# Moving the first network's limit to VectorE's PSUM read, its square and later key casts to ScalarE, and the clearing on GpSimd to a later place

## The chip, the cores and the metric

One core of a Trainium2 chip runs the whole program. Its engines are TensorE (PE in the profile), VectorE (DVE), ScalarE (ACT), GpSimd (POOL) and SyncE (SP), which issues most transfers. Each has its own queue of instructions and runs it in order; they wait for one another by semaphores. The metric is the device time of one execution in microseconds, lower is better, as the median of several runs.

## What is computed

Attention with a window of 128 keys and 4 sink keys for 2 batches, 8 heads, 768 positions and 64 channels, then two feed-forward networks on the 1536 tokens of 512 channels:

```python
keep = is_sink | in_window                     # key < 4, or 0 <= query - key < 128
scores = np.where(keep, scale * q @ k.T, -1e9)
a = exp(scores - max); a = a / (sum(a) + 1e-9); x = a @ v
h = x @ w_in                                   # 512 -> 2048
g = np.where(h >= 1, h, np.where(h <= -1, 0.0, (h + 1) ** 2 / 4))
x = g @ w_out                                  # 2048 -> 512
gate = 1 / (1 + exp(-(x @ w_gate))); val = x @ w_val   # 512 -> 1536
out = (gate * val) @ w_out2                    # 1536 -> 512
```

All in float32.

## The kernel before, in words

**Numbers in two parts.** Every float32 operand of a product is cut into a high part (a cast to fp32r) and a low part (the number minus its high part). A product is then three matmuls: high by high (L612), high by low (L613, L614). For weights ScalarE casts the high part (L990, five early ones VectorE at L861) and POOL subtracts (L1097); for the activated g it is ScalarE (L1008, `high_g`) and VectorE (L881, `low_g`).

**Tiles and stages.** The tokens are three tiles of 512. Attention of tile 0 runs alone. After that the networks run, and beside the first network of tile 0 the attention of tile 1, beside that of tile 1 the attention of tile 2. The first network of tile 2 and all of the second network have no attention beside them. Attention goes by jobs (a head and a run of query blocks) and within a job by units (128 queries): scores on PE (L635, L636), negated masked scores with their maximum on VectorE (`neg`, L800), exponential on ScalarE (`exp`, L940), from tile 1 on an overlay of two key blocks on POOL (L1088), a transpose on PE (`turn`, L650), the copy of the turned probabilities back to SBUF (`copy`, ScalarE at L949, for overlaid units VectorE at L809), the product with the values on PE (`weigh`, L668). For each job the queries are cut by ScalarE (L911) and POOL (L1059; the first two by VectorE, L764), the keys by VectorE (`high_k`, L759) and POOL (L1067). The sinks' columns are gathered (`gather`, L819), turned, cut (L962, L833) and weighed apart. At the end of a pair of heads VectorE adds 1e-9 to the row sums (L840), inverts them (L843), scales the result (`x_tokens`, L849), PE turns it (L704), and ScalarE and VectorE cut it (L977, L856).

**Order.** Every engine's instructions follow one list, `order.steps`, which the class `Order` writes. For attention, `attention` gives each stage of each unit a place: the unit's number times `pace` plus the offset in the table `ALONE` (pace 1) or `BESIDE` (pace 3.5). Beside a network a place passes with each `tick`, that is with each product of three matmuls. `activate` puts the first network's ScalarE step (`bend`) behind the up products of a chunk of 128 channels and `combine`, `high_g` and `low_g` 2, 3 and 4 places later; the down products follow two chunks behind. PE's banks are few beside a network: scores and turned probabilities share bank 2, so scores of a unit wait until the copy of the turned probabilities of an earlier one has been read out.

**The first network's activation before.** ScalarE reads the bank and writes max(0.5 h + 0.5, 0) to `half` (L999). VectorE limits this to 1 and squares it in one operation from SBUF to SBUF (L869), and then takes the maximum with the bank (L876, `g_full`).

**The start.** POOL makes constants and masks, clears `vsink` (L1033), makes `shares` (L1035 to L1039, which the overlaid copies use from tile 1 on), subtracts the first keys, and clears `pcut` and `vcut` (L1073, L1074, first used in tile 1). VectorE makes the masks (L771, L773, L775) and cuts the second half of the first queries (L764) behind them.

## Time and profile before

| | us |
|---|---|
| median of 3 runs | 699.6 (695.36 to 700.37) |
| the profiled execution | 699.86 |
| its span, first to last instruction | 698.1 |
| PE busy | 671.2 (96%) |
| DVE busy | 304.8 (44%) |
| ACT busy | 290.2 (42%) |
| POOL busy | 289.3 (41%) |

The span is what the trace shows; the 1.8 us beside it lie around the first and last instruction. Busy times of matmuls are modelled and overlap. Time at which an engine stands is named after what ended it (`<-`); that of an engine on which nobody waits costs nothing.

### The profile page before, as it was taken

The page shows a single profiled execution, that of the slowest core. Times are in us where ns is not written, and L with a number is a line of the kernel's source. Part 1 is how long each engine was busy: PE and PEld are TensorE (multiplying, and loading weights), DVE is VectorE, ACT ScalarE, POOL GpSimd, SP SyncE. Part 2 cuts the span into 40 slices and gives each one's busy share as a digit, 9 for nine tenths or more (in the row PEclk, how much of TensorE's full clock was granted, in tenths as well). Part 3 has the DMA queues.
Part 4 walks back from the last instruction along what each step waited for, and adds up shares of the span by engine and source line. Part 5 has one row for each costly group of instructions (what it writes and reads, how often), then busy time and mean ns, then how long its engine had stood idle before and what let it go on. Part 6 is the DMA issues. An engine that isn't in the chain of part 4 may idle for free.

```text
span 698.1 us, 9063 instructions
## 1 busy us (share of the span) xinstructions
PE 671.2 (96%) x3219; PEld 546.7 (78%) x3219; DVE 304.8 (44%) x618; ACT 290.2 (42%) x647; POOL 289.3 (41%) x266
## 2 busy tenths in 40 slices
PE   6997999998899998999999999999999999999998
PEld 4876878777687886878888888888888888888886
DVE  6757566674676667557455341111121111211111
ACT  4865455655544565445455451112321122321122
POOL 5676556673644776346687640002220002300021
PEclk9999999999999999999999999999999999999999
DMA  4563233444322221224454430002130002310011
GB/s 135 174 168 109 70 97 103 118 131 113 89 78 62 88 76 52 71 76 121 120 162 138 135 111 0 1 1 60 46 120 1 1 0 63 123 42 1 0 31 60
DMA packets 66846, 54.89 MB, mean 79 GB/s; under 512 B 4656, under 2 KB 54192, under 8 KB 66800
## 3 DMA queue, kind: packets, MB, share of 16 engines
q1 hardware_dynamic: 66112, 53.91, 26.9%
q8 instruction: 26, 0.43, 0.2%
q10 hardware_dynamic: 688, 0.39, 0.2%
q14 instruction: 20, 0.16, 0.1%
HBM read 54.81 MB, written 3.15 MB: 83 GB/s over the span
## 4 chain that ended last, share of the span: by engine, by line
PE 80%; DVE 9%; ACT 3%; DMA 3%; POOL 2%; issue 2%; DVEq 0%; ACTq 0%
PE bank L612 23%; PE bank L614 23%; PE bank L613 23%; PE bank L668 4%; DVE half_activated L869 2%; PE bank L635 2%; PE bank L650 2%; POOL weight_low_early L1097 1%; PE bank L636 1%; DVE g_full L876 1%; DMA weight_stage<-in_w_in 1%; POOL weight_low_late L1097 1%; PE bank L704 1%; DMA weight_stage<-in_w_gate 1%; DVE g_low L881 1%
## 5 line engine op out<-in xcount | busy, mean ns | idle before, releaser
L1097 POOL TENSOR_TENSOR weight_low_early<-weight_stage,weight_high_early 128x512 fp32r<-128x512 f32 x122 | 165.5, 1364 | 298.4 <-ACT weight_high_early L990 295.6
L876 DVE TENSOR_TENSOR g_full<-bank,half_activated 128x512 f32<-128x512 f32 x84 | 58.1, 691 | 206.3 <-PE bank L614 189.4
L612 PE MATMUL bank<-x_high,weight_high_early 128*128 128x512 f32 x324 | 131.9, 407 | 0.1
L614 PE MATMUL bank<-x_high,weight_low_early 128*128 128x512 f32 x324 | 128.2, 396 | 0.0
L613 PE MATMUL bank<-x_low,weight_high_early 128*128 128x512 f32 x324 | 127.9, 395 | 0.0
L1008 ACT CAST g_high<-g_full 128x512 fp32r<-128x512 f32 x84 | 52.1, 620 | 136.6 <-DVE g_full L876 135.3
L881 DVE TENSOR_TENSOR g_low<-g_full,g_high 128x512 fp32r<-128x512 f32 x84 | 69.4, 826 | 42.9 <-ACT g_high L1008 42.7
L990 ACT CAST weight_high_early<-weight_stage 128x512 fp32r<-128x512 f32 x117 | 70.4, 616 | 42.3 <-PE bank L614 19.0
L612 PE MATMUL bank<-g_high,weight_high_early 128*128 128x512 f32 x192 | 78.6, 409 | 0.0
L614 PE MATMUL bank<-g_high,weight_low_early 128*128 128x512 f32 x192 | 75.2, 391 | 0.0
L613 PE MATMUL bank<-g_low,weight_high_early 128*128 128x512 f32 x192 | 75.2, 391 | 0.0
L614 PEld LDWEIGHTS bank<-x_high,weight_low_early 128*128 128x128 f32 x324 | 61.7, 190 | 13.6
L612 PEld LDWEIGHTS bank<-x_high,weight_high_early 128*128 128x128 f32 x324 | 62.0, 191 | 11.1 <-POOL weight_low_early L1097 0.9
L613 PEld LDWEIGHTS bank<-x_low,weight_high_early 128*128 128x128 f32 x324 | 61.9, 191 | 10.3
L940 ACT ACTIVATE prob<-neg_scores,neg_max 128x260 f32<-128x260 f32 (+1 forms) x96 | 47.4, 494 | 43.1 <-DVE neg_max L800 42.6
L869 DVE SCALAR_TENSOR_TENSOR half_activated<-half_activated 128x512 f32<-128x512 f32 x48 | 46.3, 965 | 37.2 <-ACT half_activated L999 36.9
L1002 ACT ACTIVATE half_activated<-bank 128x512 f32<-128x512 f32 x36 | 21.5, 598 | 98.6 <-PE bank L614 98.6
L613 PE MATMUL bank<-x_low,weight_high_late 128*128 128x512 f32 x156 | 61.7, 395 | 0.0
L614 PE MATMUL bank<-x_high,weight_low_late 128*128 128x512 f32 x156 | 61.6, 395 | 0.0
L612 PE MATMUL bank<-x_high,weight_high_late 128*128 128x512 f32 x156 | 61.6, 395 | 0.0
L668 PEld LDWEIGHTS bank<-values,probT 128*128 128x128 f32 x352 | 51.9, 193 | 10.4 <-issue 3.0
L668 PE MATMUL bank<-values,probT 128*128 128x64 f32 x352 | 51.9, 267 | 1.3 <-ACT probT L949 0.8
(102 smaller groups left out, 1041.8 us busy)
## 6 DMA issues: line engine op xcount, KB each, us to landing
weight_stage<-in_w_mid SPq DMA_DIRECT2D x42, 256.0 KB, 2.8
weight_stage<-in_w_in SPq DMA_DIRECT2D x40, 256.0 KB, 2.8
weight_stage<-in_w_out SPq DMA_DIRECT2D x22, 256.0 KB, 2.7
weight_stage<-in_w_gate SPq DMA_DIRECT2D x18, 256.0 KB, 2.8
weight_stage<-in_w_val SPq DMA_DIRECT2D x18, 256.0 KB, 2.9
out<-out_stage SPq DMA_DIRECT2D x12, 256.0 KB, 2.1
k_raw<-in_kT SPq DMA_DIRECT2D x16, 165.0 KB, 3.1
q_raw<-in_qT SPq DMA_DIRECT2D x15, 128.0 KB, 3.2
```

The lines of the kernel that those rows point to most:

```text
L612: ten.matmul(dst, lhs[0], rhs[0], start=first, stop=False)
L613: ten.matmul(dst, lhs[0], rhs[1], start=False, stop=False)
L614: return ten.matmul(dst, lhs[1], rhs[0], start=False, stop=last)
L668: done = ten.matmul(o[:, place * P + h * HD:place * P + (h + 1) * HD], probT[:, u % PTN, c * P:(c + 1) * P], values[:, pair % VALUES, base ...
L869: vec.scalar_tensor_tensor(out=half[:, i, :], in0=half[:, i, :], scalar=1.0, in1=half[:, i, :], op0=ALU.min, op1=ALU.mult).then_inc(sem["s ...
L876: vec.tensor_tensor(gfull[:, i, :], bk[:, :], half[:, i, :], ALU.max if net == 0 else ALU.mult).then_inc(sem["s_full"], 1)
L881: vec.tensor_tensor(gl[:, g % GDEPTH, :], gfull[:, g % 2, :], gh[:, g % GDEPTH, :].bitcast(F32), ALU.subtract).then_inc(sem["s_g_low"], 1)
L940: sca.activation(prob[:, i, n, cols], negS[:, u % 4, cols], ACT.Exp, bias=nmax[:, i, n:n + 1], scale=-1.0, accum_out=rsum[:, pair % 2, pla ...
L990: sca.copy(slot_high[slot], wstage[:, n % STAGES, :]).then_inc(sem["s_weight_high_scalar"], 1)
L1002: sca.activation(half[:, i, :], bk[:, :], ACT.Sigmoid).then_inc(sem["s_half"], 1)
L1008: sca.copy(gh[:, g % GDEPTH, :], gfull[:, g % 2, :]).then_inc(sem["s_g_high"], 1)
L1097: gps.tensor_tensor(slot_low[slot], wstage[:, n % STAGES, :], slot_high[slot].bitcast(F32), ALU.subtract).then_inc(sem["s_weight_low"], 1)
```

## The change

**Activation of the first network.** A new step `limit` on VectorE reads the bank and writes min(max(h, -1), 1) to `half`. ScalarE's `bend` then waits for it and takes (0.5 c + 0.5) squared from `half` to `half`, with the function Square. VectorE's L869 is gone, the maximum with the bank stays. The second network's steps are as before.

**Work that changes engine.** The 24 key casts (`high_k`) and 16 gathers of tiles 1 and 2 go from VectorE to ScalarE. The 12 additions of 1e-9 to the row sums (new step `sum`) go to ScalarE too, for all tiles.

**Clearing.** The clearing of `pcut` and `vcut` moves from POOL's start to place 13 of tile 0's attention, the making of `shares` to place 15.

**Places.** Both tables have new numbers, of which the diff shows a line each. `combine`, `high_g` and `low_g` of tiles 0 and 1 of the first network stand at 1.8, 3 and 5.4 places (as whole places 2, 3 and 6), all the others at 0, 3.6 and 6.

```diff
--- before.py
+++ after.py
@@ -24,13 +24,17 @@
-ALONE = dict(scores=0, neg=.5, exp=1, high_q=.1, high_k=.1, low_q=.6, low_k=.6, load=1, gather=1.9, turn_sinks=3.2, copy_sinks=3.5, weigh_sinks=4.3, turn=2.1, copy=2.5,
...
-BESIDE = dict(scores=0, neg=0.3, exp=1.2, high_q=1.1, high_k=-1.5, low_q=0.95, low_k=1.75, load=5.2, gather=4.2, turn_sinks=5.8, copy_sinks=7.5,
+ALONE = dict(sum=3.6, scores=0, neg=0.5, exp=1, high_q=0.1, high_k=0.2, low_q=0.6, low_k=0.6, load=1.4, gather=1.9, turn_sinks=2.2, copy_sinks=3.5,
...
+BESIDE = dict(sum=2, scores=0, neg=0.3, exp=1.2, high_q=0.5, high_k=-1.5, low_q=-1.85, low_k=1.55, load=6.2, gather=5.2, turn_sinks=5.8,
...
+LATER_ZEROS, LATER_SHARES = 13, 15
+PLACES_0 = dict(combine=1.8, high_g=3, low_g=5.4)
+PLACES_1 = dict(combine=0, high_g=3.6, low_g=6)
@@ -318,6 +322,7 @@
...
             if last and j == geo.jobs_of(t, kc)[-1]:
+                place(at, "sum", pair)
                 place(at, "norm", pair)
@@ -368,6 +373,8 @@
...
         self.have("combine", g - 2)
+        if net == 0:
+            self.put("limit", g, net, t, f)
         self.put("bend", g, net, t, f)
@@ -379,7 +386,9 @@
...
 
-        for places, action in ((2, combine), (3, lambda: self.put("high_g", g)), (4, lambda: self.put("low_g", g))):
+        at = PLACES_0 if net == 0 and t < 2 else PLACES_1
+        for places, action in ((at["combine"], combine), (at["high_g"], lambda: self.put("high_g", g)),
+                               (at["low_g"], lambda: self.put("low_g", g))):
             self.due.append((self.place + places, action))
@@ -415,6 +424,8 @@
...
         early.append((.5, 1, lambda: self.add("later_masks")))
+        early.append((LATER_ZEROS, 6, lambda: self.add("zero")))
+        early.append((LATER_SHARES, 6, lambda: self.add("shares")))
         for n, at in enumerate(FIRST_STAGES):
@@ -783,7 +794,7 @@
...
-                elif kind == "high_k":
+                elif kind == "high_k" and geo.job(at[0])[2] == 0:
@@ -809,7 +820,7 @@
...
-                elif kind == "gather":
+                elif kind == "gather" and geo.job(at[0])[2] == 0:
@@ -836,9 +847,6 @@
...
                     i, u = pair % 2, geo.last_unit(geo.jobs_of(*divmod(pair, KC))[-1])
-                    own.wait_ge("s_exp", u + 1)
-                    vec.tensor_scalar(rinv[:, i, :, :], rsum[:, i, :, :], 1e-9, None,
-                                      ALU.add).then_inc(sem["s_inverse"], 1)
                     own.wait_ge("s_inverse", 2 * pair + 1)
@@ -860,16 +868,19 @@
...
                                     wstage[:, n % STAGES, :]).then_inc(sem["s_weight_high_vector"], 1)
+                elif kind == "limit":
+                    g, net, t, f = at
+                    bk = bank[order.bank[("up", net, t, f, "in")]]
+                    own.wait_ge("s_up", order.up_no[(net, t, f, "in")])
+                    if g >= 2:
+                        own.wait_ge("s_full", g - 1)
+                    vec.tensor_scalar(half[:, g % 2, :], bk[:, :], -1.0, 1.0, ALU.max, ALU.min).then_inc(sem["s_limited"], 1)
                 elif kind == "combine":
...
                     own.wait_ge("s_half", g + 1)
-                    if net == 0:
-                        vec.scalar_tensor_tensor(out=half[:, i, :], in0=half[:, i, :], scalar=1.0, in1=half[:, i, :],
-                                                 op0=ALU.min, op1=ALU.mult).then_inc(sem["s_square"], 1)
-                        own.wait_ge("s_square", g + 1)
-                    else:
+                    if net == 1:
                         own.wait_ge("s_up", order.up_no[(net, t, f, "val")])
@@ -915,6 +926,13 @@
...
 
+            def later_k(j):
+                i, (_, _, k1, k2) = j % 2, geo.cuts_of(j)[0]
+                own.wait_ge(*landed("k", 32, j, 0))
+                own.wait_ge("s_qk", geo.last_unit(j - 2) + 1)
+                own.wait_ge("s_high_k", geo.cut_before(j))
+                sca.copy(khigh[:, i, k1:k2], kraw[:, j % RAWS, k1:k2]).then_inc(sem["s_high_k"], 1)
+
             high_q(0, 0)
@@ -924,6 +942,25 @@
...
                     high_q(*at)
+                elif kind == "high_k" and geo.job(at[0])[2] >= 1:
+                    later_k(*at)
+                elif kind == "gather" and geo.job(at[0])[2] >= 1:
+                    j, = at
+                    s, hb, t, b, qbs, k0 = geo.job(j)
+                    pair, h, sinks = geo.pair_of(j), hb % geo.per, geo.outside(qbs)
+                    own.wait_ge("s_exp", geo.last_unit(j) + 1)
+                    own.wait_ge("s_sinks_turned", pair - 1)
+                    own.wait_ge("s_gather", geo.with_sinks(j) - 1)
+                    sca.copy(psink[:, pair % 2, 0:len(sinks) * geo.per * SINKS].rearrange(
+                        "p (n h s) -> p n h s", h=geo.per, s=SINKS)[:, :, h, :],
+                             prob[:, j % 2, sinks[0]:len(qbs), SINK]).then_inc(sem["s_gather"], 1)
+                elif kind == "sum":
+                    pair, = at
+                    i, u = pair % 2, geo.last_unit(geo.jobs_of(*divmod(pair, KC))[-1])
+                    own.wait_ge("s_exp", u + 1)
+                    if pair >= 2:
+                        own.wait_ge("s_norm", pair - 1)
+                    sca.activation(rinv[:, i, :, :], rsum[:, i, :, :], ACT.Copy, bias=1e-9).then_inc(sem["s_inverse"], 1)
                 elif kind == "exp":
@@ -957,7 +994,7 @@
...
                     else:
-                        own.wait_ge("s_zeroed", 4)
+                        own.wait_ge("s_zeroed", 3)
                         for row in (2 * ROWS, 0):
@@ -992,13 +1029,13 @@
...
                     bk = bank[order.bank[("up", net, t, f, which)]]
-                    own.wait_ge("s_up", order.up_no[(net, t, f, which)])
-                    if g >= 2:
-                        own.wait_ge("s_full", g - 1)
                     if net == 0:
-                        sca.activation(half[:, i, :], bk[:, :], ACT.Relu, bias=one_half[:, 0:1],
+                        own.wait_ge("s_limited", g + 1)
+                        sca.activation(half[:, i, :], half[:, i, :], ACT.Square, bias=one_half[:, 0:1],
                                        scale=0.5).then_inc(sem["s_half"], 1)
                     else:
+                        own.wait_ge("s_up", order.up_no[(net, t, f, which)])
+                        own.wait_ge("s_full", g - 1)
                         sca.activation(half[:, i, :], bk[:, :], ACT.Sigmoid).then_inc(sem["s_half"], 1)
@@ -1032,14 +1069,7 @@
...
 
-            gps.memset(shares[:], 1.0).then_inc(sem["s_zeroed"], 1)
-            own.wait_ge("s_zeroed", 2)
-            gps.affine_select(out=shares[:, 0, :], in_=shares[:, 0, :], compare_op=ALU.is_gt, fill=0.0, base=0,
-                              pattern=[[-1, P]], channel_multiplier=1).then_inc(sem["s_shares"], 1)
-            gps.affine_select(out=shares[:, 1, :], in_=shares[:, 1, :], compare_op=ALU.is_ge, fill=0.0, base=0,
-                              pattern=[[1, P]], channel_multiplier=-1).then_inc(sem["s_shares"], 1)
-
-            lows, queries, overlays = [0], [0], [0]
+            lows, queries, overlays, zeroed = [0], [0], [0], [1]
 
@@ -1048,7 +1078,9 @@
...
 
-                own.wait_ge("s_zeroed", 1)
+                own.wait_ge("s_zeroed", zeroed[0])
+                if zeroed[0] == 4:
+                    own.wait_ge("s_shares", 2)
                 if j or n:
@@ -1070,14 +1102,27 @@
...
             low_k(0, 1)
-            gps.memset(pcut[:].bitcast(F32), 0.0).then_inc(sem["s_zeroed"], 1)
-            gps.memset(vcut[:].bitcast(F32), 0.0).then_inc(sem["s_zeroed"], 1)
             for step in order.steps:
...
                     low_k(*at)
+                elif kind == "zero":
+                    own.wait_ge("s_low_q", queries[0])
+                    gps.memset(pcut[:].bitcast(F32), 0.0).then_inc(sem["s_zeroed"], 1)
+                    gps.memset(vcut[:].bitcast(F32), 0.0).then_inc(sem["s_zeroed"], 1)
+                    zeroed[0] = 3
+                elif kind == "shares":
+
+                    own.wait_ge("s_low_q", queries[0])
+                    gps.memset(shares[:], 1.0).then_inc(sem["s_zeroed"], 1)
+                    own.wait_ge("s_zeroed", 4)
+                    gps.affine_select(out=shares[:, 0, :], in_=shares[:, 0, :], compare_op=ALU.is_gt, fill=0.0, base=0,
+                                      pattern=[[-1, P]], channel_multiplier=1).then_inc(sem["s_shares"], 1)
+                    gps.affine_select(out=shares[:, 1, :], in_=shares[:, 1, :], compare_op=ALU.is_ge, fill=0.0, base=0,
+                                      pattern=[[1, P]], channel_multiplier=-1).then_inc(sem["s_shares"], 1)
+                    zeroed[0] = 4
                 elif kind == "overlay":
```

VectorE's queue at the start of tile 1's attention beside tile 0's network, before (the first two scores of tile 1, L800, and the first three chunks of the network):

```order
164 L856 TENSOR_TENSOR x_low<-bank,x_high 128x512
165 L759 CAST k_high<-k_raw 128x396
166 L800 ISA neg_scores,neg_max<-bank,bias_rest 128x260
...
168 L869 SCALAR_TENSOR_TENSOR half_activated<-half_activated 128x512
169 L876 TENSOR_TENSOR g_full<-bank,half_activated 128x512
170 L800 ISA neg_scores,neg_max<-bank,bias_rest 128x260
...
172 L881 TENSOR_TENSOR g_low<-g_full,g_high 128x512
173 L869 SCALAR_TENSOR_TENSOR half_activated<-half_activated 128x512
174 L876 TENSOR_TENSOR g_full<-bank,half_activated 128x512
175 L881 TENSOR_TENSOR g_low<-g_full,g_high 128x512
176 L809 TENSOR_TENSOR probT<-bank,share_of_columns 128x256
```

The same place in the changed kernel (L877 is `limit`, L820 the copy of the turned probabilities):

```order
159 L864 TENSOR_TENSOR x_low<-bank,x_high 128x512
160 L811 ISA neg_scores,neg_max<-bank,bias_rest 128x260
...
162 L877 TENSOR_SCALAR half_activated<-bank 128x512 x2
163 L887 TENSOR_TENSOR g_full<-bank,half_activated 128x512
164 L811 ISA neg_scores,neg_max<-bank,bias_rest 128x260
...
166 L820 TENSOR_TENSOR probT<-bank,share_of_columns 128x256
167 L877 TENSOR_SCALAR half_activated<-bank 128x512
168 L892 TENSOR_TENSOR g_low<-g_full,g_high 128x512
169 L887 TENSOR_TENSOR g_full<-bank,half_activated 128x512
170 L892 TENSOR_TENSOR g_low<-g_full,g_high 128x512
```

The first copy of turned probabilities stood behind two L869, two L876 and two `low_g`; now it stands behind two limits and one L887, and the key cast is gone from in front.

ScalarE's queue at that place, before and then in the changed kernel (there L934 is the key cast, L1034 the square, L977 the exponential):

```order
105 L999 ACTIVATE half_activated<-bank,one_half 128x512
106 L911 CAST q_cut<-q_raw 64x256
107 L940 ACTIVATE prob,row_sum<-neg_scores,neg_max 128x260
108 L999 ACTIVATE half_activated<-bank,one_half 128x512
109 L990 CAST weight_high_early<-weight_stage 128x512
```

```order
110 L934 CAST k_high<-k_raw 128x396
111 L922 CAST q_cut<-q_raw 64x256
112 L1034 ACTIVATE half_activated<-half_activated,one_half 128x512
113 L977 ACTIVATE prob,row_sum<-neg_scores,neg_max 128x260
114 L1034 ACTIVATE half_activated<-half_activated,one_half 128x512
```

The key cast stands in front of the query cut, and the square, which waits for VectorE, in front of the exponential.

POOL's queue behind its first rows, before and then in the changed kernel:

```order
23 L1067 TENSOR_TENSOR k_low<-k_raw,k_high 128x264
24 L1073 MEMSET prob_sinkT_cut 96x256
25 L1074 MEMSET values_sink_cut 96x2048
26 L1067 TENSOR_TENSOR k_low<-k_raw,k_high 128x528
27 L1059 TENSOR_TENSOR q_cut<-q_raw,q_cut 64x512
```

```order
26 L1091 TENSOR_TENSOR q_cut<-q_raw,q_cut 64x512
27 L1099 TENSOR_TENSOR k_low<-k_raw,k_high 128x528
28 L1113 MEMSET prob_sinkT_cut 96x256
29 L1114 MEMSET values_sink_cut 96x2048
30 L1119 MEMSET share_of_columns 128x256
31 L1121 AFFINE_SELECT share_of_columns<-share_of_columns 128x128
32 L1123 AFFINE_SELECT share_of_columns<-share_of_columns 128x128
33 L1091 TENSOR_TENSOR q_cut<-q_raw,q_cut 64x512
```

The two memsets stood behind the second key subtraction of 264 columns; now they stand with the making of `shares` behind the fourth one of 528 columns, ahead of the query cut of the next job.

## Rows read from the trace of the kernel before

**Rows 1.** Page, part 1: busy us, share of the span, instructions of each engine

```profile
PE 671.2 (96%) x3219; PEld 546.7 (78%) x3219; DVE 304.8 (44%) x618; ACT 290.2 (42%) x647; POOL 289.3 (41%) x266
```

**Rows 2.** Stretches: us, busy (instructions) of PE, PEld, DVE, ACT, POOL, clock, DMA, GB/s

```profile
0.00:17.40 17.40, 11.79 (x53) 7.67 (x54) 10.87 (x35) 8.04 (x24) 10.42 (x20) 0.90 0.50 135
...
17.40:52.30 34.90, 33.84 (x238) 29.08 (x237) 22.68 (x85) 27.74 (x97) 24.70 (x20) 0.95 0.60 171
52.30:192.30 140.00, 127.53 (x665) 102.38 (x663) 89.05 (x197) 78.04 (x195) 83.48 (x84) 0.99 0.37 104
192.30:310.00 117.70, 113.38 (x594) 93.15 (x594) 75.09 (x168) 59.62 (x137) 63.66 (x64) 0.99 0.25 72
310.00:375.00 65.00, 64.89 (x287) 53.44 (x286) 38.76 (x40) 35.87 (x62) 47.05 (x34) 1.00 0.46 133
375.00:698.10 323.10, 319.76 (x1392) 260.99 (x1390) 68.34 (x95) 80.90 (x137) 60.04 (x46) 1.00 0.16 46
...
66.00:69.40 3.40, 3.40 (x12) 2.92 (x11) 2.01 (x6) 2.38 (x6) 2.65 (x5) 0.50 0.47 138
192.30:195.70 3.40, 3.40 (x10) 2.83 (x10) 3.12 (x5) 1.46 (x4) 2.31 (x3) 0.50 0.26 77
```

**Rows 3.** Waits of PE: line, whom it waited for: us in total, times, longest

```profile
PE bank L635 <- DVE probT L809: 6.5, 5, 3.9
PE bank L704 <- DVE x_tokens L849: 4.0, 6, 1.2
PE bank L650 <- DVE neg_max L800: 3.0, 5, 1.6
PE bank L635 <- DVE q_cut L764: 2.8, 1, 2.8
PE bank L635 <- DVE prob_sinkT_cut L833: 1.7, 7, 0.2
...
PE bank L668 <- ACT probT L949: 0.8, 2, 0.5
```

**Rows 4.** Timeline, 59 to 65 us: start, us, engine, line, tiles, [idle before]

```profile
60.17 1.76 DVE L869 SCALAR_TENSOR_TENSOR half_activated<-half_activated 128x512 f32<-128x512 f32 x1
...
59.65 1.73 POOL L1097 TENSOR_TENSOR weight_low_early<-weight_stage,weight_high_early 128x512 fp32r<-128x512 f32 x1
...
64.51 0.36 PE L635 MATMUL bank<-k_high,q_cut 128*128 128x260 f32 x1 [3.86 <-DVE probT L809]
```

**Rows 5.** Groups of DVE, 50 to 310 us: busy us, mean ns, idle before

```profile
L869 DVE SCALAR_TENSOR_TENSOR half_activated<-half_activated 128x512 f32<-128x512 f32 x32 | 29.0, 907 | 11.6 <-ACT half_activated L999 11.4
...
L876 DVE TENSOR_TENSOR g_full<-bank,half_activated 128x512 f32<-128x512 f32 x32 | 22.1, 691 | 1.1
...
L759 DVE CAST k_high<-k_raw 128x264 fp32r<-128x264 f32 (+2 forms) x23 | 16.0, 697 | 0.0
L819 DVE COPY prob_sink<-prob 128x8 f32<-128x8 f32 (+1 forms) x16 | 7.6, 476 | 0.1
...
L840 DVE TENSOR_SCALAR row_inverse<-row_sum 128x8 f32<-128x8 f32 x8 | 5.3, 664 | 0.7 <-ACT prob L940 0.7
```

**Rows 6.** Timeline of DVE and POOL at the start and near 27 us

```profile
6.78 2.84 DVE L773 TENSOR_SCALAR key_below_n_sink<-key_position,limits_float 128x128 f32<-128x128 f32 x1
...
6.80 0.75 POOL L1067 TENSOR_TENSOR k_low<-k_raw,k_high 128x264 fp32r<-128x264 f32 x1 [0.66 <-ACT k_high L916]
...
7.73 1.80 POOL L1074 MEMSET values_sink_cut<- 96x2048 f32 x1
...
27.46 0.43 DVE L759 CAST k_high<-k_raw 128x528 fp32r<-128x528 f32 x1
...
29.19 1.27 POOL L1059 TENSOR_TENSOR q_cut<-q_raw,q_cut 64x512 fp32r<-64x512 f32 x1 [2.09 <-ACT q_cut L911]
```

**Rows 7.** Groups of ACT by form, whole span: busy us, mean ns

```profile
L999 ACT ACTIVATE half_activated<-bank,one_half 128x512 f32<-128x512 f32 x48 | 32.9, 685 | 26.5 <-PE bank L614 26.2
...
L911 ACT CAST q_cut<-q_raw 64x512 fp32r<-64x512 f32 x15 | 9.2, 611 | 0.0
```

8 lines of the change are left out of this document (4 added, 4 removed).

## Prediction

> **What bounds the kernel now.** I read the page first: TensorE (PE) is busy for 671.2 us of the 698.1 us span [rows 1]. So only the other 26.9 us, and time at a lower clock, can be won. Next comes the table of stretches [rows 2]. Span minus PE busy leaves 5.6 us idle in the first 17.4 us, 1.1 us in the rest of the attention that runs alone (to 52.3 us), 12.5 us beside tile 0's network (to 192.3 us), 4.3 us beside tile 1's (to 310 us), 0.1 us while late weights are cut (to 375 us), and 3.3 us in all the rest, nearly all of it after the last product. From 310 us on nothing is to be had. The stretch from 52.3 to 310 us holds 16.8 us of waiting.
>
> The list of PE's waits says for whom [rows 3]: VectorE (DVE) ends nearly all of them, with the turned probabilities (L809, 6.5 us), the normalised tokens (L849, 4.0), the negated scores (L800, 3.0), the first query cut (L764, 2.8) and the cut sink probabilities (L833, 1.7).
>
> The largest wait shows the pattern [rows 4]. PE stands 3.86 us before the scores at 64.51 us, because scores and turned probabilities share bank 2 and DVE's copy L809 has not emptied it. Ahead of that copy in DVE's queue is the L869 that began at 60.17 and took 1.76 us, and it overlaps a POOL subtraction that began at 59.65 and took 1.73 us. In the list of groups between 50 and 310 us [rows 5] L869 has a mean of 907 ns, L876 on as many elements, but out of PSUM, one of 691, the copy L819 with at most 16 columns one of 476 and L840, with 8, one of 664. The last two are too long for their size; POOL is busy beside them.
>
> Twice in this stretch the granted clock also falls to 0.5 for 3.4 us, at 66.0 and 192.3 us, each right after PE had stood still [rows 2]. 3.4 us at 1.2 instead of 2.4 GHz does the work of 1.7 us, so each fall costs 1.7 us.
>
> **The change, part by part.** *Start.* DVE's L773, on 128 columns, began at 6.78, took 2.84 us and ended at 9.62, with POOL's clearing of vcut (L1074, 7.73 to 9.53) beside it; the query cut L764, for which PE waits 2.8 us, is queued behind it [rows 6, 3]. With the clearing gone from there, POOL's run ends with the key subtraction ahead of it, at 7.55 us (6.80 and 0.75). I take L773 to end at 7.6: **-2.0 us**.
>
> *Later clearing.* The two memsets and the shares now stand on POOL behind the fourth 528-column key subtraction. Behind that one POOL stood for 2.09 us until the query cut at 29.19 [rows 6]. The moved work is at least the 1.80 us of L1074, with its four small companions about 3.0 us, so the next cut comes about 0.9 us late. And DVE casts keys at 27.46 (L759), inside that run (it would begin at 27.1), with the next score reductions queued behind it. If the cast waits as L773 did, 2 us come back; if it slips in between, nothing does. I take **+1.7 us**, nearer to L773 as the nearest row, bounds 0 and +3.0. The Trainium skill's "SBUF — State Buffer" (on which operations take the shared port pair) says a cast in the two-port mode is blocked fully by the GpSimd operation that began first, for its whole length. By that rule alone this term would be +2.0 and the start would gain nothing; L773's 2.84 us agrees.
>
> *DVE's relief from 52.3 to 310 us.* L869 (32 in this stretch, 29.0 us) is replaced by a limit that reads PSUM. The trace has no such tensor_scalar; the nearest row is L876 at 0.69 us, so 22.1 us: 6.9 less. The key casts (16.0 us for 23 of the 24 that move), the gathers (7.6) and the sums (5.3) leave DVE [rows 5]. Together 35.8 of the 164.1 us that DVE is busy in the two stretches [rows 2], and above all the operations that a POOL operation stretches. In the order, at tile 1's start, the copy of the turned probabilities also stands ahead of both low_g and of the third limit instead of behind them. Behind the first two limits, an activation and two reductions it would be done by about 60 us, so of the 3.9 us I leave 0.5.
>
> For the rest I go by cause. Of x_tokens' 4.0 us, whose chain had L840 in it, 1.0 stays. Of L800's 3.0, 1.5 stays. Of L809's other 2.6, 1.0 stays. The 1.7 on L833, whose chain goes through ScalarE's copies and stays as it is, stays whole. That removes 3.4 + 3.0 + 1.5 + 1.6 = 9.5, and about 0.5 of smaller waits: **-10.0 us** of 16.8. The bounds are 0 (the relief only makes DVE idle longer) and -14.3 (all but L833's and ScalarE's own).
>
> *Clock.* Of the two falls I take one to go, since the one at 66.0 follows the 3.86 us wait: **-1.7 us**, bounds 0 and -3.4.
>
> *ScalarE's load.* It takes on 24 key casts, 16 gathers and 12 sums. L911 casts 512 columns in 0.61 us [rows 7], and the moved casts have 264, 396 or 660, eight of each, so about 0.6 us on the mean and 14 us; the gathers and the sums together are some 5 us more, if each costs 0.2. ScalarE goes from 137.7 to about 157 of 257.7 us, 61% [rows 2], so no bound. Square should cost what L999 does, 0.69 us [rows 7]. The Trainium skill's "VectorE: DVE Perf Modes" (on the TRN2 errata) gives a ScalarE operation from SBUF 52 cycles more than one from PSUM; as an estimate from that page Square costs 0.04 us more, 2 us over the 48 and on ScalarE only.
>
> But the change adds a wait. ScalarE's square now waits for DVE's limit, so for 0.69 us after the up product ScalarE stands, with queries' and keys' casts and exponentials queued behind, for which PE's next transposes wait. Then DVE's combine waits for the square. What hides it is distance: an exponential stands 1.2 places into a unit and its transpose 5, 3.8 places of three products (0.23 us each, 323.1 us for 1392 in [rows 2]), 2.6 us. Without that cover 32 times 0.69 are 22 us. I charge **+2.0 us** (three such waits exposed), with the bounds 0 and +22.
>
> *From 310 us on* PE has 0.1 us of idle time and the late weights come through ScalarE and POOL. The limit is done while ScalarE casts weights, and L869's SBUF operation beside POOL is gone. I cost it at nothing. If ScalarE's added wait reached the weights, each would cost PE up to 0.69 us.
>
> *Sum:* -2.0 + 1.7 - 10.0 - 1.7 + 2.0 = -10.0 us. Against the profiled execution's own 699.86 us (span 698.1) that is 689.9; the median of the three runs, 699.6, is only 0.3 below it. **Forecast: 690 us**, own range 686 to 694.
>
> **The rivals.** *(A) Nearly every wait goes.* The reordering could have hit more than the one place I followed. Then it is -2.0 + 0.5 - 14.3 - 3.4 = -19.2: about 681 us. For it: almost all waits end with DVE. Against it: L833's waits and those at the tile's edge remain, where four x_low copies stand together on DVE.
>
> *(B) The relief mostly isn't where PE waits.* DVE was idle for over a third of this stretch already (164.1 of 257.7 us busy), so only its position at each wait counts. If just the 3.4 us at 64.5 and two more go, the start nets nothing and ScalarE takes 2, it is 699.9 - 3.4 - 2 + 2: about 696 us, within 1%. The same holds if the clearing costs the full 3.0.
>
> *(C) Slower: the two engines wait in turn.* Each of the 32 activations of tiles 0 and 1 holds ScalarE for the limit and DVE for the square. If the cover of 2.6 us is used up by the casts added in front of the exponentials, each exposed one costs 0.69 us. The gains above are 12 us net of the clearing; it turns where more than 17 of 32 are exposed, and all 32 give 699.9 - 12 + 22 = about 710 us. Against it: PE's largest wait for ScalarE is the 0.8 us on L949 [rows 3], and the load stays at 61%.
>
> **How the numbers follow.** The forecast has 0.57, (B) 0.27, (A) 0.09, (C) 0.07. The range of 8 in 10 runs from 684 (most of A left out) to 699 (C and the tail of B left out). A measurement of this kernel tells about 1% from no change, which is 692.6 and 706.6 us. Of the forecast's own chance about 0.50 lies under 692.6, with A 0.59. B and the forecast's upper end give 0.35, C above 706.6 and a little more 0.06.
>
> **What would show it.** In the changed profile: L773's successor takes under 1 us and PE's first score wait is about 0.8 us instead of 2.8; a POOL memset of 1.8 us near 26 us with a stretched key cast beside it; the limit has a steady 0.69 us with no spread; DVE busy falls from 304.8 by about 40 us, ScalarE's rises by about 20; the wait at 64.5 us is under 1 us and one clock fall is missing; PE idle from 52 to 300 us is 6 to 8 us. The forecast is wrong if waits of PE on ScalarE's exponentials or on the limit's bank grow beyond 3 us, or if PE waits for weights after 300 us.

## Result and profile after

| | before | changed |
|---|---|---|
| median of the runs, us | 697.59 (4 runs, 695.36 to 700.37) | 688.29 (4 runs, 687.36 to 690.24) |
| profiled execution (span) | 699.86 (698.1) | 688.69 (687.0) |

The ratio is 0.987, with a 95% interval from 0.9843 to 0.9896: faster by 1.3%. The lines of the page's part 1 and of the table of stretches that answer to [rows 1] and [rows 2] (same stretches; the work in them has moved to the left):

```profile
PE 668.2 (97%) x3218; PEld 544.7 (79%) x3219; DVE 261.0 (38%) x566; ACT 303.7 (44%) x699; POOL 282.1 (41%) x266
```

```profile
0.00:17.40 17.40, 14.02 (x75) 9.22 (x77) 10.06 (x43) 10.34 (x32) 8.76 (x15) 1.00 0.51 136
17.40:52.30 34.90, 33.51 (x233) 28.05 (x231) 22.17 (x73) 28.43 (x98) 28.48 (x26) 1.00 0.65 178
52.30:192.30 140.00, 131.68 (x684) 106.86 (x683) 74.50 (x178) 87.33 (x231) 81.97 (x88) 0.98 0.38 106
192.30:310.00 117.70, 115.98 (x608) 96.02 (x607) 65.75 (x151) 68.01 (x157) 66.30 (x66) 1.00 0.27 77
310.00:375.00 65.00, 64.44 (x284) 52.81 (x283) 28.50 (x37) 34.66 (x58) 43.14 (x33) 1.00 0.49 140
```

VectorE is down by 43.8 us, ScalarE up by 13.5, and TensorE's idle time from 52.3 to 310 us went from 16.8 us to 8.3 + 1.7 = 10.0. Over the whole span its idle time fell by 8.1 us (26.9 to 18.8) and its busy time by 3.0; the second is about what two falls of the clock fewer give back (below). The list of PE's waits from 50 to 310 us, against [rows 3]:

```profile
PE bank L661 <- DVE neg_max L811: 3.8, 4, 1.9
PE bank L646 <- DVE prob_sinkT_cut L844: 1.8, 7, 0.4
PE bank L646 <- DVE probT L820: 1.1, 2, 0.6
PE bank L715 <- DVE x_tokens L857: 0.8, 1, 0.8
PE bank L679 <- ACT probT L986: 0.8, 2, 0.5
```

Turned probabilities fell from 6.5 to 1.1 us and x_tokens from 4.0 to 0.8; the maxima rose from 3.0 to 3.8. The largest wait still stands a little behind product 13 (see the landmarks below), at half the size and for another result. The timeline from 58 to 62 us answers to [rows 4]: two g_low and two g_full stand in VectorE's queue ahead of the maximum.

```profile
59.33 0.69 DVE L892 TENSOR_TENSOR g_low<-g_full,g_high 128x512 fp32r<-128x512 f32 x1 [0.69 <-ACT g_high L1045]
...
59.94 0.68 DVE L887 TENSOR_TENSOR g_full<-bank,half_activated 128x512 f32<-128x512 f32 x1
...
60.54 0.42 DVE L811 CUSTOM_DVE_ANT_0 neg_scores<-bank,bias_rest 128x260 f32<-128x260 f32 x1
...
61.11 0.33 PE L661 MATMUL bank<-identity,prob 128*128 128x128 f32 x1 [1.88 <-DVE neg_max L811]
```

A landmark for both traces is the start of each network product's high part (L612 before, L623 after, 816 in each). It tells where the 11.1 us between the two spans lie:

| up to the start of | before, us | changed, us | gained in this piece |
|---|---|---|---|
| product 1 | 48.71 | 46.72 | 2.0 |
| product 13 | 59.79 | 56.36 | 1.4 |
| product 321 | 352.62 | 340.83 | 8.4 |
| product 816 | 693.92 | 682.75 | -0.6 |

The piece with the 8.4 us holds 6.8 us less of idle time. The loss of 0.6 us at the end is for the most part one new wait of PE, 0.56 us for POOL's weight_low (L1142) at 363.45.

**The clock has to be kept apart.** Before, the granted clock fell to 0.5 for 3.4 us at 11.4, 48.9, 66.0 and 192.3 us; in the changed kernel twice, at 61.2 (right behind the 1.88 us wait) and at 163.6 (with waits of 0.46 and 0.84 us close to it):

```profile
61.20:64.70 3.50, 3.50 (x11) 2.83 (x12) 1.68 (x4) 1.91 (x6) 3.42 (x5) 0.51 0.52 151
163.60:167.10 3.50, 3.49 (x11) 2.92 (x12) 1.29 (x2) 0.99 (x2) 0.00 (x0) 0.51 0.28 67
```

But the number of falls is not a property of the program. Over the 70 runs of the kernel before that went with the experiments, the mean granted clock lay between 0.989 and 0.998, and the time with it: the 27 runs at 0.997 or more have a mean of 695.9 us, the 9 at 0.990 or less one of 699.6. So beside the median I give each kernel's mean time less what the clock took, that is less span x (1 - granted clock), called **net** below. Before: 697.1 on the mean, 3.5 for the clock, net 693.6. Changed: 688.5, 2.9, net 685.6. The net gain is 8.0 us. The net is a help for comparison only: between the two groups of runs above it overcorrects, as the clock's share differs by some 5 us and the times by 3.8. The net values of the table below have standard errors of 0.1 to 0.6 us.

### The profile page after: what moved, and what is told of

Its sections match the earlier page's. It is cut to its first block, busy times and chain, and to the rows that moved or that the text cites. A ratio compares the mean times of both kernels' runs of the same rounds, so it can differ in the third digit from the quotient of the medians.

```text
span 687.0 us, 9190 instructions
## 1 busy us (share of the span) xinstructions
PE 668.2 (97%) x3218; PEld 544.7 (79%) x3219; DVE 261.0 (38%) x566; ACT 303.7 (44%) x699; POOL 282.1 (41%) x266
## 4 chain that ended last, share of the span: by engine, by line
PE 85%; DVE 4%; ACT 3%; DMA 3%; issue 2%; POOL 2%; DVEq 0%; ACTq 0%
PE bank L623 25%; PE bank L625 24%; PE bank L624 24%; PE bank L679 4%; PE bank L646 2%; PE bank L661 2%; PE bank L647 1%; DMA weight_stage<-in_w_in 1%; DVE half_activated L877 1%; POOL weight_low_early L1142 1%; POOL weight_low_late L1142 1%; DMA weight_stage<-in_w_gate 1%; PE bank L715 1%; ACT weight_high_early L1027 1%; ACT half_activated L1034 1%
## 5 line engine op out<-in xcount | busy, mean ns | idle before, releaser
L1142 POOL TENSOR_TENSOR weight_low_early<-weight_stage,weight_high_early 128x512 fp32r<-128x512 f32 x122 | 160.1, 1319 | 295.3 <-ACT weight_high_early L1027 293.3
L887 DVE TENSOR_TENSOR g_full<-bank,half_activated 128x512 f32<-128x512 f32 x84 | 58.0, 691 | 246.4 <-PE bank L625 192.2
L623 PE MATMUL bank<-x_high,weight_high_early 128*128 128x512 f32 x324 | 130.7, 403 | 0.6 <-POOL weight_low_early L1142 0.6
L625 PE MATMUL bank<-x_high,weight_low_early 128*128 128x512 f32 x324 | 126.8, 391 | 0.0
L892 DVE TENSOR_TENSOR g_low<-g_full,g_high 128x512 fp32r<-128x512 f32 x84 | 68.0, 810 | 44.6 <-ACT g_high L1045 44.5
L623 PE MATMUL bank<-g_high,weight_high_early 128*128 128x512 f32 x192 | 79.4, 414 | 0.0
L623 PEld LDWEIGHTS bank<-x_high,weight_high_early 128*128 128x128 f32 x324 | 61.2, 189 | 11.6 <-POOL weight_low_early L1142 1.6
L624 PEld LDWEIGHTS bank<-x_low,weight_high_early 128*128 128x128 f32 x324 | 61.2, 189 | 10.1
L623 PE MATMUL bank<-x_high,weight_high_late 128*128 128x512 f32 x156 | 61.6, 395 | 0.0
L1034 ACT ACTIVATE half_activated<-half_activated,one_half 128x512 f32<-128x512 f32 x48 | 34.7, 723 | 56.5 <-DVE half_activated L877 56.4
L977 ACT ACTIVATE prob<-neg_scores,neg_max 128x260 f32<-128x260 f32 (+1 forms) x96 | 47.2, 492 | 27.9 <-DVE neg_max L811 27.4
```

Source lines behind the costliest of these rows:

```text
L623: ten.matmul(dst, lhs[0], rhs[0], start=first, stop=False)
L624: ten.matmul(dst, lhs[0], rhs[1], start=False, stop=False)
L625: return ten.matmul(dst, lhs[1], rhs[0], start=False, stop=last)
L887: vec.tensor_tensor(gfull[:, i, :], bk[:, :], half[:, i, :], ALU.max if net == 0 else ALU.mult).then_inc(sem["s_full"], 1)
L892: vec.tensor_tensor(gl[:, g % GDEPTH, :], gfull[:, g % 2, :], gh[:, g % GDEPTH, :].bitcast(F32), ALU.subtract).then_inc(sem["s_g_low"], 1)
L977: sca.activation(prob[:, i, n, cols], negS[:, u % 4, cols], ACT.Exp, bias=nmax[:, i, n:n + 1], scale=-1.0, accum_out=rsum[:, pair % 2, pla ...
```

## Experiments

Twelve kernels ran. E1, E3, E5, E7 and E12 start from the kernel before, the others from the changed one. Ratios are to the kernel before on the same chip.

| | edit | median (runs) | ratio, 95% | net |
|---|---|---|---|---|
| before | | 696.7 (70) | 1 | 693.6 |
| E1 | + late clearing | 696.70 (12) | 0.9999 [0.9982, 1.0015] | 694.0 |
| E12 | + clearing behind the first mask | 696.50 (12) | 0.9996 [0.9980, 1.0013] | 693.5 |
| E3 | + limit and square | 700.29 (12) | 1.0039 [1.0021, 1.0056] | 697.3 |
| E5 | + moved casts, gathers, sums | 695.43 (10) | 0.9981 [0.9967, 0.9996] | 690.4 |
| E7 | + new places | 697.91 (10) | 1.0017 [0.9998, 1.0037] | 694.9 |
| changed | | 688.29 (4) | 0.9870 [0.9843, 0.9896] | 685.6 |
| E2 | early clearing | 690.24 (6) | 0.9900 [0.9872, 0.9928] | 686.1 |
| E4 | old activation | 693.48 (8) | 0.9947 [0.9930, 0.9965] | 688.8 |
| E6 | old places | 693.98 (10) | 0.9949 [0.9929, 0.9969] | 691.1 |
| E11 | casts and gathers back on VectorE | 692.92 (7) | 0.9932 [0.9909, 0.9956] | 690.2 |
| E9 | limit twice | 706.35 (4) | 1.0136 [1.0105, 1.0166] | 703.7 |
| E10 | clearing in pieces | 689.99 (6) | 0.9890 [0.9862, 0.9918] | 685.6 |
| E13 | E10 + earlier maximum | 688.15 (6) | 0.9874 [0.9850, 0.9898] | 687.3 |

E4 and E5 spend 2.1 us outside the span, the others 1.7 to 1.8, so 0.4 us of their times isn't in the work that the traces show.

### The start and the clearing: E1, E2, E12, E10

**E1.** The kernel before with step kinds "zero" and "shares" as in the change's diff, and nothing else:

```diff
+        early.append((LATER_ZEROS, 6, lambda: self.add("zero")))
+        early.append((LATER_SHARES, 6, lambda: self.add("shares")))
...
-            gps.memset(pcut[:].bitcast(F32), 0.0).then_inc(sem["s_zeroed"], 1)
-            gps.memset(vcut[:].bitcast(F32), 0.0).then_inc(sem["s_zeroed"], 1)
...
```

> The kernel before, with only the clearing of vcut and pcut and the shares moved from POOL's start to places 13 and 15. Theory (start): L773's 2.84 us beside POOL's 1.80 us memset is what makes PE's first score wait 2.8 us, so the first products start about 2.0 us earlier as soon as the memset is gone, whatever else stays. The memset then stands near 26 us with a stretched key cast beside it, which gives back 0 to 1 us. Expected: first network product 1.0 to 2.0 us earlier than in the kernel before, time 697.0 to 698.8 where the kernel before has 699.9; the 3.86 us wait at 64.5 us unchanged. Rival (the start's gain comes from the new places of the casts, such as high_k and load in the table for the stretch alone): the first score wait stays at 2.8 us and nothing is won. Rival (full blocking later): 2 us are won at the start and 2 to 3 us are lost near 27 us, time unchanged or 1 us longer.

Measured: 696.70 us, no difference, although its trace has what the theory wanted: L773's successor at 0.28 us, the first product at 46.98 us, a key cast of 2.16 us beside the memset, and the wait of 3.86 us as before. The expectation had measured its gain against the one profile of 699.86. **E2** is the reverse, the changed kernel with the clearing and the shares back at POOL's start.

> The changed kernel, with only the clearing and the shares moved back to POOL's start. Theory (start): the first score wait returns to about 2.8 us and everything is 1.0 to 2.0 us later from the first network product to the end, about 690 us against 688.7 of the changed kernel; the stretched key cast at 25 us and the wait of 0.9 us for the sink probabilities go. Rival (new places carry the start's gain): the time stays at 688.7 or falls below it, since the later clearing then only costs its 0.9 us.

Measured: 690.24 us, net 0.5 above the changed kernel, with a standard error of 0.7; the intervals overlap. The number is the theory's, the mechanism isn't: PE's longest wait for the query cut was 0.7 us, not 2.8, and the first product started at 46.69 us, not later than the changed kernel's 46.72. In E3's trace it started at 46.98. Both have the clearing at the start, so the 48.71 us of the kernel before isn't what its program gives each time. Four kernels with the same operations at this point as the one before show it: E5, E3, E7 and E2. The timelines of DVE and POOL there, against [rows 6]; first E5:

```profile
6.73 0.74 POOL L1091 TENSOR_TENSOR k_low<-k_raw,k_high 128x264 fp32r<-128x264 f32 x1 [0.71 <-ACT k_high L914]
6.78 2.76 DVE L774 TENSOR_SCALAR key_below_n_sink<-key_position,limits_float 128x128 f32<-128x128 f32 x1
```

E3:

```profile
6.74 0.75 POOL L1072 TENSOR_TENSOR k_low<-k_raw,k_high 128x264 fp32r<-128x264 f32 x1 [0.49 <-ACT k_high L921]
6.77 0.79 DVE L775 TENSOR_SCALAR key_below_n_sink<-key_position,limits_float 128x128 f32<-128x128 f32 x1
```

E2:

```profile
6.78 0.28 DVE L782 TENSOR_SCALAR key_below_n_sink<-key_position,limits_float 128x128 f32<-128x128 f32 x1
...
6.82 0.85 POOL L1102 TENSOR_TENSOR k_low<-k_raw,k_high 128x264 fp32r<-128x264 f32 x1 [0.61 <-ACT k_high L925]
```

The same operation, started within 20 ns of the same point, takes 2.76, 0.79 and 0.28 us (2.84 before, 0.76 in E7). By its ends, it either goes first (E2), or gets in after POOL's subtraction (E3 at 7.56 us, where the subtraction ends at 7.49), or waits for all three POOL operations that stand back to back (before at 9.62, where the memset ends at 9.53). The profile of the kernel before had caught the long case, with a fall of the clock behind it.

**E12** keeps the clearing at the start and takes that case away:

```diff
             low_k(0, 1)
+            own.wait_ge("s_mask", 1)
             gps.memset(pcut[:].bitcast(F32), 0.0).then_inc(sem["s_zeroed"], 1)
```

> The kernel before, with POOL's clearing still at the start, but only after VectorE has made the first mask (one wait on a semaphore ahead of the two clearings). Theory (L773's 2.84 us is an accident of the order in which VectorE and POOL begin: in the profiles taken so far the operation took 2.84, 2.76, 0.79 and 0.76 us in four kernels with the same start): L773's successor takes under 0.85 us, PE's first wait for the query cut is below 1 us, and the times lose their upper part: no run of twelve above 699.0, a median 0.5 to 1.0 us below that of the kernel before. Rival (something else in the start delays it): a wait of 2 us or more for the first query cut remains in the profile.

Its trace:

```profile
6.78 0.28 DVE L773 TENSOR_SCALAR key_below_n_sink<-key_position,limits_float 128x128 f32<-128x128 f32 x1
```

PE's first wait for the query cut is 0.7 us instead of 2.8, and the first product starts at 47.37, which is 1.3 us earlier than in the profile before and 0.4 later than in E3. The median stays (696.50 against 696.55 in that series) and one run reached 699.15. So the mechanism in the trace was as expected and its worth was not. Of the five profiles with this start and no gate, three don't have the long case, and there the added wait may cost a little; that it does is not shown.

**E10** cuts the late clearing into pieces:

```diff
-LATER_ZEROS, LATER_SHARES = 13, 15
+LATER_ZEROS, LATER_SHARES = (4.7, 8.7, 12.7, 16.7), 20.7
...
```

> The changed kernel, with the late clearing of vcut cut into four pieces of a quarter (about 0.45 us each) at places 4.7, 8.7, 12.7 and 16.7, pcut's with the first, and the shares at 20.7. Theory (a VectorE operation that meets a POOL operation waits at most for its end): the key cast of 1.94 us at 24.87 falls to under 1.2 us, the 0.9 us wait of PE for the sink probabilities at 27.28 goes, and the time is 0.5 to 1.0 us lower, 687.3 to 687.8. Rival (the wait at 27.28 comes from the order of the copies): nothing changes.

In the changed kernel the key cast beside the memset, and what PE then waited for:

```profile
24.46 1.81 POOL L1114 MEMSET values_sink_cut<- 96x2048 f32 x1
...
24.87 1.94 DVE L770 CAST k_high<-k_raw 128x528 fp32r<-128x528 f32 x1
...
27.28 0.28 PE L691 MATMUL bank<-identity,prob_sink 128*16 128x128 f32 x1 [0.94 <-DVE prob_sink L830]
```

In E10:

```profile
24.33 0.53 POOL L1118 MEMSET values_sink_cut<- 96x512 f32 x1
...
25.00 0.43 DVE L771 CAST k_high<-k_raw 128x528 fp32r<-128x528 f32 x1
```

The cast fell to 0.43 us, PE's wait for the sink probabilities at 27.28 to 0.2, and the first product came 0.4 us earlier. The time didn't fall: 689.99, the same net of 685.6. In that trace the 0.4 us had shrunk to 0.1 by product 321, and then PE waited 1.4 us for weight_low, where the changed kernel has 0.6: by product 385 it was 0.8 us behind. The expected gain was too small to be seen, and it was given back.

### Which part brings the gain: E3, E5, E7, E4, E6, E11

**E3.** The kernel before with the new activation alone:

```diff
+        if net == 0:
+            self.put("limit", g, net, t, f)
...
+                    vec.tensor_scalar(half[:, g % 2, :], bk[:, :], -1.0, 1.0, ALU.max, ALU.min).then_inc(sem["s_limited"], 1)
...
+                        sca.activation(half[:, i, :], half[:, i, :], ACT.Square, bias=one_half[:, 0:1],
...
```

> The kernel before, with only the activation of tile 0's and 1's first network done the new way: VectorE limits from PSUM, ScalarE squares, the in-place operation L869 (0.91 us on the mean, up to 1.76 beside POOL) is gone. Theory (DVE's slow operation ahead of what PE waits for): this part alone removes a good part of the 3.86 us wait at 64.5 us (limit 0.69 instead of L869's 1.76, twice ahead of the copy L809) and its clock fall of 1.7 us, and 1 to 3 us elsewhere: 694 to 697 us where the kernel before has 699.9. Rival (ScalarE's added wait of 0.69 us per activation takes it back): 699 to 702 us, with new waits of PE for ScalarE's exponentials. Rival (the new places make the gain): 699 to 700 us, the wait at 64.5 us stays above 3 us.

Measured: 700.29, slower than before by 0.2 to 0.6%, net by 3.7 us. This is the time that the rival on ScalarE's added wait named. PE's waits from 50 to 310 us in E3:

```profile
PE bank L706 <- DVE x_tokens L851: 5.3, 6, 1.9
PE bank L637 <- DVE probT L811: 4.0, 4, 2.2
PE bank L637 <- DVE prob_sinkT_cut L835: 2.2, 7, 0.8
PE bank L652 <- DVE neg_max L802: 2.0, 5, 0.7
PE bank L670 <- DVE x_low L858: 1.3, 1, 1.3
PE bank L652 <- POOL prob L1093: 1.2, 2, 0.7
```

The wait for the turned probabilities did fall from 3.9 to 2.2 us and those for the maxima by 1.0, as the theory had it, but x_tokens, x_low, the sink probabilities and POOL's overlay took more than that. The waits for ScalarE's exponentials that this rival wanted don't stand there: what comes late goes through VectorE. VectorE now waits 17.6 us for the square (26 times) in the middle of its queue, where before it waited 11.4 us (8 times) for ScalarE's step. That this is the cause is not shown, since the changed kernel has nearly the same wait (16.7 us, 24 times, below) and gains.

**E5.** The kernel before with later_k, the gathers and the sums on ScalarE, at the old places:

```diff
-                elif kind == "high_k":
+                elif kind == "high_k" and geo.job(at[0])[2] == 0:
...
+                elif kind == "high_k" and geo.job(at[0])[2] >= 1:
+                    later_k(*at)
...
```

> The kernel before, with only the work moved to ScalarE: the later tiles' key casts and gathers and the sums, all at the old places. Theory (relief: about 27 us of SBUF-only work that POOL stretches leave VectorE): a good part of the gain appears with this alone, 692 to 695 us where the kernel before has a median of 697.5, and PE's waits from 50 to 310 us fall from 16.8 us to 12 to 14, mostly those for x_tokens (4.0) and neg_max (3.0). Rival (the new places and the moved work need each other, as the limit did): 697 to 699 us. Rival (ScalarE in the way of exponentials): above 699 us.

Measured: 695.43, 0.4 above the theory's range, where the kernel before had 696.32 in that series; the clock took 5.0 us of it, and net it is 3.2 below the kernel before. PE's idle time from 52.3 to 310 us fell to 10.5 + 3.0 = 13.6 us, as the theory had it; x_tokens went from 4.0 to 1.8 us, the wait at the turned probabilities stayed:

```profile
PE bank L636 <- DVE probT L810: 6.3, 6, 3.7
PE bank L705 <- DVE x_tokens L847: 1.8, 2, 1.0
```

**E7.** The kernel before with both tables and PLACES_0 and PLACES_1 of the change:

```diff
-        for places, action in ((2, combine), (3, lambda: self.put("high_g", g)), (4, lambda: self.put("low_g", g))):
+        at = PLACES_0 if net == 0 and t < 2 else PLACES_1
+        for places, action in ((at["combine"], combine), (at["high_g"], lambda: self.put("high_g", g)),
...
```

> The kernel before, with only the new places (tables, and combine, high_g, low_g placed as in the changed kernel). Theory (places and relief need each other): 694 to 697 us where the kernel before has a median of 697.5. Rival (places carry everything): 690 us or less. Rival (places tuned for the lighter VectorE do harm on the heavier one): above 698 us, with longer waits for neg_max than 3.0 us in all.

Measured: 697.91, between the theory's range and the last rival's; net 1.3 above before, and PE's waits for the maxima at 7.5 us instead of 3.0:

```profile
PE bank L655 <- DVE neg_max L805: 7.5, 6, 3.8
```

By themselves the places do, if anything, harm, as that rival had it, and the theory's small gain isn't there.

Now the same three the other way round, out of the changed kernel. **E4** takes out the limit and the square:

```diff
-                    vec.tensor_scalar(half[:, g % 2, :], bk[:, :], -1.0, 1.0, ALU.max, ALU.min).then_inc(sem["s_limited"], 1)
...
+                        vec.scalar_tensor_tensor(out=half[:, i, :], in0=half[:, i, :], scalar=1.0, in1=half[:, i, :],
+                                                 op0=ALU.min, op1=ALU.mult).then_inc(sem["s_square"], 1)
```

> The changed kernel, with the first network's activation as before (ScalarE's Relu from PSUM, VectorE's minimum and square in place in SBUF). Theory (DVE's slow operation): the in-place operation is back with 0.9 us on the mean and up to 1.8 beside POOL; PE's waits from 52 to 310 us rise from 10.0 us by 2 to 5 us, and a third clock fall (1.7 us) may return: 691 to 695 us. Rival (new places make the gain and the activation is neutral): 688 to 690 us. Rival (ScalarE's added wait costs more than VectorE's relief brings): under 688 us.

**E6** has the old tables and combine, high_g and low_g at 2, 3 and 4 again:

```diff
-PLACES_0 = dict(combine=1.8, high_g=3, low_g=5.4)
...
+PLACES_0 = dict(combine=2, high_g=3, low_g=4)
...
```

> The changed kernel, with the places of the kernel before (both tables and combine, high_g, low_g at 2, 3, 4); limit, moved casts and late clearing stay. Theory (the places only let the limit pay, which alone cost 2.8 us on the old ones): 693 to 696 us, so the places are worth 5 to 7 us in the changed kernel. Rival (the relief does it all and the places are trimming): 689 to 691 us. Rival (places carry everything): 697 us or more, and the 2 to 4 us wait for the turned probabilities near 60 us returns.

**E11** has the later key casts and the gathers on VectorE again; the sums stay on ScalarE, so it takes out less than E5 puts in:

```diff
-                elif kind == "high_k" and geo.job(at[0])[2] == 0:
+                elif kind == "high_k":
...
-                elif kind == "gather" and geo.job(at[0])[2] == 0:
+                elif kind == "gather":
```

> The changed kernel, with the later tiles' key casts and gathers back on VectorE (16 + 8 us of its work; the sums stay on ScalarE). Theory (relief): PE's waits from 50 to 310 us rise from 10.0 us by 3 to 5, time 691 to 693.5 us against 688.3. Rival (the casts' engine doesn't matter since the places do it): 688 to 689.5 us. Rival (ScalarE is now the tight engine beside the network, since its square waits for the limit, 45 us in all): below 688 us.

Measured: 693.48, 693.98 and 692.92, all inside the ranges of the theories. Taking out the limit, the places or the moved work costs 5.2, 5.7 and 4.6 us of median, or 3.2, 5.5 and 4.6 net. Put in alone, the limit lost 3.7 us net and the places 1.3, and the moved work gained 3.2. In E6 a wait of 2.2 us for the turned probabilities at 60.23 is back; in E4 and E11 the waits for the maxima are 7.2 and 4.9 us. So the gain is not a sum of parts. Alone they add up to a net loss of 1.8 us, together to a gain of 8. The eight nets side by side show how the parts depend on each other (the kernel before, E3, E5 and E7 have the clearing early, the other four late, which E1 and E2 put at 0.5 us or less):

| net, us | without the limit | with the limit | the limit adds (minus: faster) |
|---|---|---|---|
| old places, no work moved | 693.6 | 697.3 (E3) | +3.7 |
| old places, work moved | 690.4 (E5) | 691.1 (E6) | +0.7 |
| new places, no work moved | 694.9 (E7) | 690.2 (E11, sums moved) | -4.7 |
| new places, work moved | 688.8 (E4) | 685.6 (changed) | -3.2 |

The moved work pays in each column and at either places, by 3.2 to 6.2 us. The limit pays on the new places only, with or without the moved work, and the new places bring 5.5 to 7.1 us with the limit and without it from a loss of 1.3 to a gain of 1.6. So it is the limit and the places that need each other; the medians give the same signs but for the limit at the old places with the work moved (-1.5 us).

What the limit changes on the new places: the groups from 50 to 310 us. In E4:

```profile
L875 DVE SCALAR_TENSOR_TENSOR half_activated<-half_activated 128x512 f32<-128x512 f32 x34 | 32.3, 951 | 17.8 <-ACT half_activated L1031 17.5
...
L1031 ACT ACTIVATE half_activated<-bank,one_half 128x512 f32<-128x512 f32 x34 | 23.4, 688 | 16.0 <-PE bank L623 15.8
```

In the changed kernel:

```profile
L1034 ACT ACTIVATE half_activated<-half_activated,one_half 128x512 f32<-128x512 f32 x35 | 25.3, 723 | 45.3 <-DVE half_activated L877 45.3
L887 DVE TENSOR_TENSOR g_full<-bank,half_activated 128x512 f32<-128x512 f32 x35 | 24.1, 689 | 17.2 <-ACT half_activated L1034 16.7
L877 DVE TENSOR_SCALAR half_activated<-bank 128x512 f32<-128x512 f32 x35 | 24.0, 688 | 13.6 <-PE bank L625 13.6
```

From the up product to the combination the chain was 0.69 (ScalarE) + 0.95 (VectorE) and is 0.69 (VectorE) + 0.72 (ScalarE): 0.23 us shorter each time, and VectorE has 0.26 us less to do. But in E3, which loses, the chain is also shorter (0.69 + 0.72, where before it was 0.69 + 0.91), so this alone doesn't explain the gain. Why the limit needs the new places stays open; no single wait carries it.

### How much is hidden, and a better version: E9, E13

**E9.** The changed kernel does the limit twice (the second gives the same values):

```diff
+                    vec.tensor_scalar(half[:, g % 2, :], bk[:, :], -1.0, 1.0, ALU.max, ALU.min).then_inc(sem["s_again"], 1)
+                    own.wait_ge("s_again", g + 1)
                     vec.tensor_scalar(half[:, g % 2, :], bk[:, :], -1.0, 1.0, ALU.max, ALU.min).then_inc(sem["s_limited"], 1)
```

> The changed kernel, with VectorE's limit executed twice in a row before ScalarE is released (the second gives the same values), so that VectorE has 24 us more to do between 50 and 310 us and ScalarE's square starts 0.7 us later each time. Theory (ScalarE's added wait of one limit is hidden in the changed kernel and there is slack for little more): 690 to 694 us against 688.3, PE's new waits being for VectorE (scores' maxima, turned probabilities) and for ScalarE. Rival (the wait is exposed already for each activation, so a second limit costs the same again, 32 times 0.69): 705 to 710 us. Rival (both engines have room): 688 to 689.5 us.

Measured: 706.35, 18.1 us more for 48 limits, in the range that the first rival gave. My theory of hidden work fell. From product 13 to 321, where the 32 activations of tiles 0 and 1 lie, E9 loses 13.9 us, 0.43 us each for 0.69 us more; behind that, only 0.9. The clock hides a part of it: the changed kernel's profile has both its falls in this piece, 3.4 us, and E9's has none. With them set apart it is 17.3 us, 0.54 each. The stretch from 52.3 to 310 us of the changed kernel and of E9:

```profile
52.30:310.00 257.70, 247.66 (x1291) 202.88 (x1290) 140.25 (x328) 155.34 (x387) 148.27 (x153) 0.99 0.33 93
...
52.30:310.00 257.70, 233.20 (x1226) 188.12 (x1225) 155.56 (x348) 146.36 (x374) 138.11 (x146) 1.00 0.31 87
```

PE's waits there:

```profile
PE bank L661 <- DVE neg_max L811: 9.7, 9, 2.9
PE bank L646 <- ACT probT L988: 3.8, 5, 1.1
PE bank L646 <- DVE probT L820: 3.1, 5, 1.2
```

VectorE's time and the square's delay grow together here, so E9 can't say which of them costs. It does say that beside the networks 0.7 us more between the up product and the combination is exposed by 60 to 80%, though VectorE is busy for just 54% of that stretch (140.3 of 257.7 us). By the same share the chain that the limit made 0.23 us shorter would be worth about 4.6 us (32 x 0.23 x 0.62) to 5.7 us (x 0.78), an estimate, against the 3.2 and 5.2 us of E4.

**E13.** E10 with VectorE's maximum right behind the scores:

```diff
-BESIDE = dict(sum=2, scores=0, neg=0.3, exp=1.2, high_q=0.5, high_k=-1.5, low_q=-1.85, low_k=1.55, load=6.2, gather=5.2, turn_sinks=5.8,
+BESIDE = dict(sum=2, scores=0, neg=0, exp=1.2, high_q=0.5, high_k=-1.5, low_q=-1.85, low_k=1.55, load=6.2, gather=5.2, turn_sinks=5.8,
```

> The changed kernel with the clearing in pieces, and beside the networks the scores' maximum on VectorE placed right behind the scores (0 instead of 0.3 places). In the changed kernel PE's largest wait is 1.9 us at 61.11 for that maximum, with a g_low and a g_full ahead of it in VectorE's queue. Theory (VectorE's order decides, not its load): that wait falls under 0.5 us and with it up to two others of the 3.8 us for the maxima; 685.5 to 687.5 us. Rival (the maximum comes before its scores are there and makes the operation behind it late): 688 us or more, with new waits for the products' banks or g_low.

PE's waits from 50 to 310 us in E13:

```profile
PE bank L647 <- DVE probT L821: 2.1, 4, 1.2
PE bank L662 <- DVE neg_max L812: 1.9, 3, 1.3
PE bank L647 <- DVE prob_sinkT_cut L845: 1.9, 7, 0.4
PE bank L680 <- DVE x_low L865: 1.3, 3, 0.4
PE bank L692 <- ACT prob_sink L955: 0.9, 1, 0.9
```

The 1.9 us wait is gone, and so are both falls of the clock in this trace; over the six runs the clock took 0.8 us, against 2.9 in the changed kernel and 3.9 in E10. But x_low, the turned and the sink probabilities became later, net 1.7 us were lost, and the median of 688.15 is that of the changed kernel and in the rival's range. None of these kernels beats it.

## Why the forecast held, and where its steps didn't

The forecast of 690 us was 1.7 above the median of 688.29, inside its own range of 686 to 694; against the profiled execution it said -10.0 and -11.2 came. Its terms one by one:

- **Start, -2.0.** The profile pair shows just that: first product at 46.72 instead of 48.71, and the successor of L773 (L784) at 0.28 us. As a step it failed. L773's 2.84 us was one execution's luck, and the removal of its cause is worth nothing that can be measured (E1, E12, E2). The 2.0 us also hold a fall of the clock at 11.4 us, 1.7 us, which the step did not count.
- **Later clearing, +1.7.** The stretched cast came as described (1.94 us beside the memset), and cost PE 0.94 us once. In this profile the term was 0.8 too large; over the runs it is lost together with the first, and E1's 0.0 fits the sum of both, -0.3. The Trainium skill's "SBUF — State Buffer", "SBUF: two separate sides", has the later of the two wait for the other's whole instruction. The cast agrees: it ended at 26.81, 0.5 us after the memset's end. The prediction took L773's 2.84 us as agreeing too, and they don't: L773 began at 6.78, 0.02 us ahead of POOL's subtraction, so by that rule it would have gone first, and 2.84 us are more than one instruction. The measurement decides: it waited for three.
- **VectorE's relief, -10.0 of 16.8.** PE's idle time in the stretches fell by 6.8. The turned probabilities kept 1.1 (1.5 forecast), x_tokens 0.8 (1.0), L833's 1.8 (1.7). The step that failed is that L800's waits would halve: they grew from 3.0 to 3.8 us. The new largest wait is among them, with g_low and g_full ahead of a maximum in VectorE's queue, and with the new places alone (E7) they were 7.5. Also wrong was to credit relief alone: the moved work by itself brought 3.2 us net (E5), and the limit by itself, which I had counted as 6.9 us less of VectorE, cost 3.7 (E3).
- **Clock, -1.7.** One of two falls was to go. Beside the networks two remained, at other points, and the two that went, at 11.4 and 48.9 us, had not been in the sum; for this pair of profiles they are worth 3.4 us. On the mean the clock took 3.5 us before (70 runs) and 2.9 after (4 runs): about -0.6. The direction was right, the place wrong, and against the mean the size too large by 1.1.
- **ScalarE's load and the added wait, +2.0.** The load and the time that the operations take were right: ScalarE is busy for 155.3 us from 52.3 to 310 us, about 157 forecast, and Square takes 723 ns against 688 for the form that reads PSUM. That is 0.035 us more, close to the 0.04 us estimated from the Trainium skill's "VectorE: DVE Perf Modes" (on the TRN2 errata). The step itself was wrong in two ways. The wait isn't an added one: ScalarE waits for the limit, where before VectorE waited for Relu, and the chain grew shorter. And the cover of 2.6 us, by which I hid all but three of the waits, doesn't exist as such: E9 exposes 0.43 to 0.54 of each 0.69 us. In the changed kernel the shorter chain pays (E4), in E3 it didn't.
- **From 310 us on, 0.** One wait of 0.56 us for weight_low appeared.

So the terms of the profile pair are -2.0, -1.4, -8.4 and +0.6, where -0.3, 0, -9.7 and 0 were forecast. The total held because the relief that was overrated by 1.3 us (net of clock and ScalarE) and the 0.6 at the end stood against 3.1 us of luck with the clock and the start in that one profile of before. Put otherwise, the forecast took its 10.0 us off a profile of 699.86 us, where the median of 70 runs is 696.7; taken off that, they would have given 686.7, and the gain between the medians is 8.4. Rival (B), 696 us, was nearer than its text made it look: each of E4, E6 and E11, with one part missing, ended at 693 to 694. Rival (A) is refuted by the 10.0 us of idle time that remain. Rival (C), that the two engines waiting in turn makes the kernel slower, is refuted for the changed kernel, though they do wait in turn there: VectorE 16.7 us for the square, ScalarE 45.3 us for the limit. E3, with 17.6 and 51.8 us, is slower than the kernel before, so these waits by themselves don't decide; E9 has the price of making them longer.

## What to carry to other kernels

Where an engine's queue is in strict order, a lighter operation and a new order can each lose alone and win together, as the limit and the places did: before costing an edit by the busy time that it frees, ask what stands behind it in the queue, and try parts in pairs as well as alone. Don't rest a term of a forecast on a wait that one profile shows, when it hangs on two engines starting within 50 ns of each other; a second profile of the same start tells whether it is the program's. And an engine at 54% is not idle for work that is put between two results TensorE waits for.

## What was not expected of the hardware

- One VectorE operation of 0.28 us took 0.28, 0.76, 0.79, 2.76 or 2.84 us with the same neighbours on POOL, as starts shifted by tens of ns. When it lost, it waited for one POOL operation (0.76, 0.79) or for three in a row (2.76, 2.84).
- Not every VectorE operation is stretched by a memset: in E12 the second mask's tensor_tensor, with two inputs in SBUF, took 0.29 us and the small copy behind it 1.17 us beside the same memset of 1.80 us. Beside POOL's subtraction, which reads SBUF, the first mask's tensor_tensor of the same size took 0.72 us in E12 (7.10 to 7.82; the subtraction 6.93 to 7.67).

```profile
8.12 1.80 POOL L1075 MEMSET values_sink_cut<- 96x2048 f32 x1
8.51 0.29 DVE L781 TENSOR_TENSOR bias_second<-key_below_n_sink,bias_rest 128x128 f32<-128x128 f32 x1
8.85 1.17 DVE L785 COPY bias_rest<-key_below_n_sink 128x4 f32<-128x4 f32 x1
```

- The falls of the granted clock differ from run to run of one program and make most of its spread of 5 us. E13, without a wait of PE over 1.3 us beside the networks, lost 0.8 us to them, E5, with one of 3.7 us, 5.0 us. But E9, with waits up to 2.9 us and 24.5 us of idle time there, lost 2.6 us on the mean, so the longest wait doesn't settle it.
